# Opening the gathers of a routed expert layer after the last quarter of h

## What was changed

Before it opens the gather for tile t + 2, GpSimd waits until ScalarE has taken all four quarters of h of step t. The order of GpSimd's own work is unchanged: the gather, then the scatter of step t.

```diff
             def step(t, r, s, more):
                 if more:
+                    pool.wait_ge(hth_ready, 4 * t + 4)
                     gather(t + 2, r)
                 scatter(t, r)
                 if more:
```

## The program it belongs to

```python
logits = x @ w_gate + modality_bias[modality_id]
e_idx = np.argmax(logits, axis=1)
...
for e in range(E):                     # E = 8, D = 512, F = 1024
    mask = e_idx == e
    ...
    h = np.maximum(x[mask] @ w1[e], 0.0)
    out[mask] = gate_w[mask, None] * (h @ w2[e])
```

## Baseline

| What | Value |
| --- | --- |
| timed execution, median of 3 | 1159.4 us |
| span of the profiled execution | 1294.5 us |
| TensorE busy in the profiled span | 1192.0 us (92%) |
| GpSimd busy | 555.3 us (43%) |
| VectorE busy | 674.9 us (52%) |
| ScalarE busy | 399.4 us (31%) |
| mean granted TensorE clock | 0.953 |
| first quarter of h of the first step | 731.51 us |

### One profiled run, no edit

One profiled execution on the slowest core, in us unless ns is written; L12 is line 12 of the kernel. 1 busy time (PEld: TensorE's weight loads), 2 busy tenths in 40 slices (PEclk: granted clock), 3 DMA queues, 4 the chain that ended last, 5 costly groups with the idle time before them and its releaser, 6 DMA issues.

```text
span 1294.5 us, 29767 instructions
## 1 busy us (share of the span) xinstructions
PE 1192.0 (92%) x11982; PEld 1098.4 (85%) x11983; DVE 674.9 (52%) x1260; ACT 399.4 (31%) x906; POOL 555.3 (43%) x565
## 2 busy tenths in 40 slices
PE   9989999999999999999999978897888898878887
PEld 7879999999999999999999966677777787767776
DVE  1998988988987665344545822223222432233222
ACT  1666555556555333332323301111111311111111
POOL 2446767766774555000001064443333354433333
PEclk9999999999999999999999987889889898898898
DMA  9836536437443343443446224110111011110011
GB/s 351 298 102 183 150 111 197 131 116 208 111 139 94 103 115 114 135 143 127 134 136 225 66 74 163 41 35 32 32 34 39 24 42 39 35 32 32 32 41 41
DMA packets 103779, 137.88 MB, mean 107 GB/s; under 512 B 20083, under 2 KB 70003, under 8 KB 103668
## 3 DMA queue, kind: packets, MB, share of 16 engines
q1 hardware_dynamic: 41060, 79.51, 19.4%
q10 hardware_dynamic: 53040, 36.29, 9.6%
q0 software_dynamic: 9568, 20.51, 4.9%
HBM read 93.58 MB, written 43.21 MB: 106 GB/s over the span
## 4 chain that ended last, share of the span: by engine, by line
PE 46%; another core or an unknown queue 10%; issue 3%; DVE 1%; ACT 1%; POOL 0%; DMA 0%; ACTq 0%; POOLq 0%; DVEq 0%
PE rt L787 6%; PE rt L788 6%; PE rt L789 6%; PE x2p L787 5%; PE ab L789 5%; PE x2p L789 5%; PE x2p L788 5%; PE ab L788 5%; PE ab L787 5%; DVE htl L1980 1%; ACT hth L1406 1%; PE ab L943 0%; DMA out<-y_out,tok_c 0%; DVE gl L1545 0%
## 5 line engine op out<-in xcount | busy, mean ns | idle before, releaser
L1980 DVE SCALAR_TENSOR_TENSOR htl<-ab,hth 128x512 fp32r<-128x512 f32 x76 | 52.3, 691 | 292.2 <-ACT hth L1406 222.7
L788 PE MATMUL ab<-xtl,e1h 128*128 128x256 f32 x608 | 171.6, 282 | 4.3 <-issue 4.3
L789 PE MATMUL ab<-xth,e1l 128*128 128x256 f32 x608 | 170.2, 280 | 4.2 <-issue 4.2
L787 PE MATMUL ab<-xth,e1h 128*128 128x256 f32 x608 | 170.5, 280 | 3.0 <-issue 2.8
L1406 ACT ACTIVATE hth<-ab 128x512 fp32r<-128x512 f32 x76 | 45.3, 598 | 414.3 <-PE ab L789 229.8
L752 POOL DMA_INDIRECT xq<-x_rows,idx_q x152 | 145.1, 955 | 55.9 <-issue 42.9
L763 POOL DMA_INDIRECT out<-y_out,tok_c x38 | 38.5, 1014 | 243.6 <-DVE y_out L2001 240.0
L787 PE MATMUL x2p<-e2h,hth 128*128 128x512 f32 x152 | 70.7, 465 | 64.1 <-DVE htl L1980 59.2
L787 PEld LDWEIGHTS ab<-xth,e1h 128*128 128x128 f32 x608 | 114.8, 189 | 5.6 <-issue 4.9
L788 PEld LDWEIGHTS ab<-xtl,e1h 128*128 128x128 f32 x608 | 115.1, 189 | 5.2 <-issue 4.5
L789 PEld LDWEIGHTS ab<-xth,e1l 128*128 128x128 f32 x608 | 115.0, 189 | 3.3 <-issue 3.3
(11 more groups left out here) (236 smaller groups left out, 3528.3 us busy)
## 6 DMA issues: line engine op xcount, KB each, us to landing
gr<-g_rows SPq DMA_DIRECT2D x36, 512.0 KB, 3.5
kv<-in_v SPq DMA_DIRECT2D x24, 512.0 KB, 4.7
qt<-in_q ACTq DMA_DIRECT2D x38, 256.0 KB, 4.3
kv<-in_k SPq DMA_DIRECT2D x16, 576.0 KB, 5.3
g_rows<-gst ACTq DMA_DIRECT2D x72, 128.0 KB, 2.8
g_rows<-gst ACTq DMA_DIRECT2D x36, 256.0 KB, 3.2
x_rows<-xr SPq DMA_DIRECT2D x36, 256.0 KB, 2.2
stage<-in_moe_w SPq DMA_DIRECT2D x8, 1024.0 KB
```

What stands on the lines that cost most here:

```text
L787: pe.matmul(outp, lh, rh, start=first, stop=False)
L788: pe.matmul(outp, lh, rl, start=False, stop=False)
L789: return pe.matmul(outp, ll, rh, start=False, stop=last)
L1980: dve.scalar_tensor_tensor(out=htl[:, fs, :].rearrange("p f n -> p (f n)"), in0=ab[n // 2][:, n % 2, :], scalar=0.0, in1=hth[:, fs, :].rea ...
```

## A guess before measuring

TensorE was taken to set the pace: 735 us plus roughly 421 us at full clock is 1156 of the timed 1159.4 us. Adding 3.5 us at the end to 1159.4 gave 1163 us, range 1150 to 1173.

## Measured

The kernel needs nearly the same time, 0.41% more.

The changed kernel takes 1163.62 us (median of 4 runs, 1162.38 to 1164.12) beside 1159.6 us of the kernel before (4 runs): the ratio is 1.0041, 95% interval 1.0027 to 1.0055. It is slower by 4.0 us. The profiled execution of the changed kernel took 1162.38 us and spans 1160.7 us, so it is close to the timed ones; the first profiled execution of the kernel before, with its 1294.5 us, was not.

A forecast was written before the change was run, and what follows sets the result against it.

The forecast's parts named there:

- the long holes of the first profile: Expert stage, fourth quarter of h ten microseconds after the third: mostly the profiled execution's, almost nothing to gain in timed runs.
- stalls: Timed run of the kernel before: some 3 us left beyond the 1156 us filled by TensorE's work at full clock.
- the steps before the last lose nothing by the later gather: Steady steps: gather opens about 11 us later, transfers last 12.3 us, still landing before VectorE needs them; no loss.
- The sum of the tail: Last step: both output scatters stand behind the gather, last ending near 16 us instead of 12.5; some 3.5 us added.
- The strongest way to the other side: Wait for the gather's end, 3 us in each of 18 steps, vanishes: about 1105 us; chance of faster 0.20.

## Afterwards

### Why the prediction was right

The forecast was 1163 us with a range of 1150 to 1173, slower as the likeliest case; measured was 1163.62 us beside 1159.6. The main cause of the 4.0 us is the end of the last step: GpSimd works in order, the change makes it open a gather of ten transfers half a step (10.0 us) later, and the two scatters of the last output tile stand behind that gather. With the change the second half of y was ready at 1152.49 us, and its scatter began only at 1157.45 us, 5.0 us later; in the kernel before, profiled a second time, it began 0.9 us after its data (1150.56 and 1151.46 us). From the start of the last half of y to the end it takes 8.60 us with the change and 5.16 us in the kernel before. Two more kernels, compared with 1158.59 us of the kernel before, show that this is the whole loss: with the wait left out of the last step alone, the time was 1158.71 us (0.9992 of before, interval 0.9983 to 1.0002); with the wait in the last step alone, it was 1162.42 us (1.0033, interval 1.0021 to 1.0045).

**That the long holes of the first profile were not in the timed runs: right.** The prediction scaled the 470.5 us that TensorE was busy after 735 us by the mean granted clock to 421 us, added 735, and found that 1156 of the timed 1159.4 us were filled. In the traces without holes TensorE's busy time there is 416.7 us (the changed kernel), so the estimate was 1% high. The kernel before, profiled again, spans 1155.3 us; its TensorE is busy for 413.00 of 413 us between 735 and 1148 us at full clock, and its last product ends at 1149.8 us. So the fall of the profiled span from 1294.5 to 1160.7 us is not a gain of the change: the same unchanged kernel shows it too. What is left behind the last product is not stalls, as the prediction put it, but the way of the last half of y to the output.

**That the steps before the last lose nothing by the later gather: right.** From the first quarter of h to the last half of y it is 419.86 us with the change and 419.83 us without. The transfers are early enough: with the change, the gather that the last step uses was opened from 1099.25 to 1111.50 us, and VectorE turned those rows from 1119.92 us, 20.7 us after the first transfer was opened (forecast: about 22).

**The sum of the tail: right in its steps, with errors that partly cancel.** The prediction counted in microseconds from the end of the last quarter of h; the measured offsets are from the trace of the changed kernel and the second trace of the kernel before:

| From the last quarter of h to | with the change: forecast | measured | before: forecast | measured |
| --- | --- | --- | --- | --- |
| first transfer of the gather | 1 | 2.1 | | |
| end of the gather | 13.5 | 14.4 | | |
| second half of y ready | | 11.1 | 11.5 | 11.1 |
| end of the last scatter | 16 | 17.0 | 12.5 | 13.0 |

The gather was put too early: it does begin 1.0 us after the quarter, but its index casts and a gap of 0.79 us come before the first transfer. The last scatter is thus issued 4.1 us later and not 3.5; the end moved by 3.4 us in the two traces (8.60 less 5.16) and by 4.0 us in the timed runs (1163.62 less 1159.6, where the interval of the ratio allows 3.1 to 6.4). That the forecast met the time within 0.6 us is therefore in part luck; that the loss is a few microseconds at the end of the last step is not.

The issue of a scatter ends before its data have landed: with the change the last one ends at 1158.46 us in GpSimd's timeline, and VectorE, which waits for it, is released at 1160.19 us. The Trainium skill, in "Perfetto Trace Analysis", section "DMA Instruction — SWDGE (GPSIMD)", says that such a window ends when the descriptors have been generated and not when the data have moved; the trace agrees, with 1.7 us between the two.

**The strongest way to the other side did not come.** The rival forecast was a wait of about 3 us per step that vanishes in the timed run, for about 1105 us. The kernel before has no such wait: in every step of its second profile the fourth quarter of h came 2.80 or 2.81 us after the third, as in the changed kernel.

### What to carry to other kernels

Before believing a hole in a profile, compare its span with the timed runs: where the busy time of the limiting engine, taken at full clock, already fills the timed run, the hole has nothing to give, and a second profile of the same kernel costs little. When transfers are moved later on an engine that works in order, the steady steps may have slack for it and the last step none, as here (419.86 beside 419.83 us for the steps, 8.60 beside 5.16 us at the end). Look at what then stands ahead of the final store. Here it was a gather for a tile that never comes, since 19 tiles (0 to 18) are worked off and step 18 gathers for tile 20; leaving it out was not tried.

### What the runs showed that was not expected

The unchanged kernel gave a profiled span of 1294.5 us once and 1155.3 us the next time, while its 25 timed runs on the second occasion lay between 1156.47 and 1161.4 us. In that long execution, in 15 of the 19 steps, the fourth quarter of h came 2.1 to 2.2 us after GpSimd had issued the last gather transfer of a step (for example, gather issue ended at 1073.61, 1102.17 and 1131.71 us; the quarter began at 1075.71, 1104.31 and 1133.84 us), so the tie to the gather looked firm. TensorE did no work there from 1072 to 1076 us; its granted clock was 0.55 from 1074 to 1076, 0.50 (the lower level of 1.2 GHz) from 1076 to 1080 and 1.00 from 1082 us, when it had been busy again for some time. Neither holes nor low clock in this stage were seen in four other traces, two of which (the kernel before again, and the wait in the last step alone) have the same order of gather and quarters in all or nearly all steps. What held ScalarE in that one execution is open: no experiment was made on it. Nor does a run show whether the change would help in an execution that has such holes.

A second thing: VectorE is released 1.73 us after the issue of the last scatter has ended with the change (1158.46 to 1160.19 us), and 2.35 us after it in the second trace of the kernel before (1152.47 to 1154.82 us). This takes 0.6 us off the 4.1 by which the issue is later, so that the two traces differ by only 3.4 us at the end. It is not shown to come of the change: in the first trace of the kernel before the same stretch is 1.73 us as well (1292.33 to 1294.06 us). Why it varies was not tried.
